# Turning the forget logits half a unit further ahead in a linear-attention stage

## Chip, cores and metric

The kernel runs on one core of one Trainium2 chip. The metric is the device time of one execution in microseconds; the median of several runs is quoted.

## What is computed

A gated linear attention feeds a capacity-limited mixture of experts and that a second network. Only the first stage is touched:

```python
f = 1.0 / (1.0 + np.exp(-f_logit))            # q, k, v, f_logit: (4, 8, 768, 48)
state = np.zeros((B, H, D, D))
for t in range(S):
    state = f[:, :, t, :, None] * state + np.einsum('bhd,bhe->bhde', k[:, :, t], v[:, :, t])
    y[:, :, t] = np.einsum('bhd,bhde->bhe', q[:, :, t], state)
```

The 3072 rows of y (384 wide) are then routed to 8 experts of 384 rows each, and go through w1, w2, w_in and w_out.

## The kernel before, in words

**Units.** The sequence is cut into 6 tiles of 128 steps for each of 4 batches: 24 units, numbered n = 4 * tile + batch. The function `units` writes the first four out, runs tiles 1 to 4 in a hardware loop whose body holds four units, and writes the last four out. A flag `more` is true in units 0 to 21 (there is a unit n + 2 to prepare), and `more_state(tt)` is true in all tiles but the last. Each engine has its own function `unit`, so each engine's order of work is written by hand, and semaphores tie them together.

**Mathematics of a unit.** The 8 heads are handled in 4 pairs, with channels on the partitions. f, k and q are loaded with the steps on the partitions and turned by TensorE (four 128 x 128 transposes each, `turn`, line 1434) into PSUM banks fT_ps, kT_ps, qT_ps. ScalarE takes e_x = exp(-f) (line 817) and den = e_x + 1 (line 821), both in `exp(n)`. VectorE's scan `products` (line 1038) gives the running product grow = 1 / decay. ScalarE's `decays` takes the logarithm (line 827) and the exponential of its negative (line 831, guess). GpSimd's `refine` makes decay of it in three steps (lines 706, 709, 714), and line 701 copies its last column. VectorE scales k by grow (`scale_k`, line 1044) and q by decay (`scale_q`, line 1049).

**TensorE's order in unit n.** Turn f(n+2) at the head (1482); the product A of scaled k and q (1494, in half-array tiles of 64 rows); turn scaled k back to kn (1505); turn k(n+2) (1508); turn q(n+1) (1510); `turn_y(n-1)`, which turns the output of the unit before and forms the gate's logits (1476); the product of state and q (1521); kn by v (1530, called kv here); and A by v (1537, called y). The last tile has no 1505 and 1530.

**ScalarE's order in unit n.** `exp(n+2)`; the copy of kn (874); `x_out(n-1)`, which waits for turn_y(n-1) (842, 845); `decays(n+2)`; the rounding of a weight chunk to its high part (852); the copy of y (865).

**VectorE's order in unit n.** The causal mask (1087), `products(n+2)`, `scale_k(n+2)`, `scale_q(n+1)`, the sum with the state (1106), the logits (1054), the state's decay (1112).

**GpSimd's order in unit n.** `refine(n+2)`, and from unit 4 on `split_chunk(n-4)`, which forms the low part of a weight chunk (line 733, w_low) and so frees its slot.

**SP's order.** SP issues all loads in one queue. In turn for each n from 4: f(n), k(n), q(n), v(n) (line 548), the store of x(n-5) (566), and the chunk n - 4 of the second network's weights (558, 561). The input buffers hold four units: f(n) waits until f(n-4) has been turned. A chunk with n >= 8 waits until the chunk four before it, which had its slot, has been split by GpSimd. So f(n+5) stands in the queue behind chunk n, and that one waits for the split of chunk n - 4, GpSimd's last work in unit n:

```python
for n in range(B, NT):
    load(n, "fkqv")
    if n > B:
        store_x(n - B - 1)
    for m in chunks_of(n):
        load_chunk(m)
```

For n = 22 and n = 23, `chunks_of` gives three chunks instead of one.

Of the kernel before, what the change touches and what calls it, by code (L numbers as in the profile page):

```python
# [15 lines left out]
B, H, S, D = 4, 8, 768, 48  # L16
DM = H * D
NTOK = B * S
NT = NTOK // P
# [39 lines left out]
def build(nc, q, k, v, f, wg, w1, w2, wi, wo, out):  # L59
    ctx = ExitStack()  # L60
    with ctx:
# [382 lines left out]
        def units(eng, body):  # L444
# [6 lines left out]
            for b in range(B):  # L451
                body((TT - 1) * B + b, TT - 1, b, b < B - 2)

        def start_of(n):

            return n if isinstance(n, int) else NT
# [18 lines left out]
        def more_state(tt):  # L475

            return not isinstance(tt, int) or tt < TT - 1

        def by_pair(ap):
            return ap.rearrange("p (g t) -> p g t", t=P)  # L480
# [331 lines left out]
        def _(act):  # L812
            def exp(n):
                act.wait_ge(f_turned, n + 1)
                if start_of(n) >= 1:
                    act.wait_ge(den_done, n)
                act.activation(e_x[:, :], fT_ps, ACT.Exp, scale=-1.0).then_inc(exp_done, 1)
                act.wait_ge(exp_done, n + 1)
                if start_of(n) >= 1:
                    act.wait_ge(grow_done, n)  # L820
                act.activation(den[:, :, 1:], by_pair(e_x[:, :]), ACT.Copy, bias=1.0).then_inc(den_done, 1)

            def decays(n):
                act.wait_ge(grow_done, n + 1)
                if start_of(n) >= 1:
                    act.wait_ge(guess_done, n)
                act.activation(by_pair(lnr[:, :]), grow[:, :, 1:], ACT.Ln).then_inc(ln_done, 1)
                act.wait_ge(ln_done, n + 1)
                if start_of(n) >= 1:
                    act.wait_ge(decay_done, n)  # L830
                act.activation(guess[:, :], lnr[:, :], ACT.Exp, scale=-1.0).then_inc(guess_done, 1)

            act.preload_act_table_set("natural_log_exp_and_others")
            for n in range(2):
                exp(n)
                decays(n)

            def x_out(n, tt, b):
                act.wait_ge(x_ready, n + 1)
                if start_of(n) >= 2:  # L840
                    act.wait_ge(l_copied, n - 1)
                act.copy(l_part[:, b % 2, :, :], x_ps[:, :, 2 * D:PAIR_OUT]).then_inc(l_parted, 1)
                if start_of(n) >= B:
                    act.wait_ge(x_stored[b], 16 * tt)
                act.copy(x_nat[:, b, :].rearrange("p (g c) -> p g c", c=2 * D), x_ps[:, :, 0:2 * D]).then_inc(x_copied, 1)
# [8 lines left out]
            def chunks_round(n, tt, b):  # L854
                if not isinstance(n, int):
                    chunk_round(n - B, b, tt)
                else:
                    for m in chunks_of(n):
                        chunk_round(m, slot_of(m), sum(slot_of(i) == slot_of(m) for i in range(m + 1)))

            def y_out(n, b):
                act.wait_ge(y_ready, n + 1)
                if start_of(n) >= 2:
                    act.wait_ge(x_ready, n - 1)
                act.copy(yT[:, b % 2, :], yT_ps).then_inc(yT_copied, 1)

            def unit(n, tt, b, more):
                if more:
                    exp(n + 2)
                if more_state(tt):  # L870
                    act.wait_ge(kn_ready, n + 1)
                    if start_of(n) >= 1:
                        act.wait_ge(kv_ready, n)
                    act.copy(kn[:, :], kn_ps).then_inc(kn_copied, 1)
                opening = isinstance(n, int) and n == 0
                if opening:
                    y_out(n, b)
                if start_of(n) >= 1:
                    x_out(n - 1, tt - (b == 0), (b - 1) % B)
                if more:  # L880
                    decays(n + 2)
                if not opening:
                    chunks_round(n, tt, b)
                    y_out(n, b)
            units(act, unit)
            go = steep_flag(act)
            x_out(NT - 1, TT - 1, B - 1)
# [536 lines left out]
        def _(pe):  # L1424
# [12 lines left out]
            def turn_f(n, tt, b):  # L1437
                if start_of(n) >= 1:
                    pe.wait_ge(exp_done, n)
                turn(n, tt, b, f_in, fT_ps, loaded_f, f_turned)  # L1440
# [6 lines left out]
            def turn_q(n, tt, b):  # L1447
                if start_of(n) >= 1:
                    pe.wait_ge(q_scaled, n)
                turn(n, tt, b, q_in, qT_ps, loaded_q, q_turned)  # L1450

            def busy(count):
                for i in range(count):
                    pe.matmul(p4[:, P * (i % 4):P * (i % 4) + P], ident[:, :], ident[:, :], start=True, stop=True)
# [23 lines left out]

            def unit(n, tt, b, more):
                i = b % 2  # L1480
                if more:
                    turn_f(n + 2, tt + b // 2, (b + 2) % B)
                if isinstance(n, int) and n == 0:
                    busy(BUSY[2])
                    pe.wait_ge(pads_done, 7)
                pe.wait_ge(q_scaled, n + 1)
                pe.wait_ge(k_scaled, n + 1)
                if start_of(n) >= 1:
                    pe.wait_ge(masked, n)
                pe.sem_inc(passed, 1)  # L1490
                for g in range(PAIRS):
                    for j in range(2):
                        r = slice(HALF * j, HALF * j + HALF)
                        last = pe.matmul(a_ps[j][:, P * g:P * g + P], k_sc[r, i, P * g:P * g + P], q_sc[r, i, P * g:P * g + P],  # L1494
                                         start=True, stop=True)
                last.then_inc(a_ready, 1)
                if not more_state(tt) and b == B - 1:
                    pe.wait_ge(steep_rows, 1)
                    pe.wait_ge(exp_done, NT)
                    pe.matmul(p0[:, 0:1], ones[:, :], steep_sum[:, :], start=True, stop=True).then_inc(steep_summed, 1)  # L1500
                if more_state(tt):
                    if start_of(n) >= 1:
                        pe.wait_ge(kv_added, n)
                    for g in range(PAIRS):
                        last = pe.transpose(kn_ps[:, P * g:P * g + P], k_sc[:, i, P * g:P * g + P], ident[:, :])  # L1505
                    last.then_inc(kn_ready, 1)
                if more:
                    turn_k(n + 2, tt + b // 2, (b + 2) % B)
                if more or b < B - 1:
                    turn_q(n + 1, tt + (b + 1) // B, (b + 1) % B)  # L1510
                if start_of(n) >= 1:
                    turn_y(n - 1, 1 - i)
                if start_of(n) >= B:
                    pe.wait_ge(state_done, n - B + 1)
                if start_of(n) >= 1:
                    pe.wait_ge(yT_copied, n)
                pe.sem_inc(passed, 1)
                for h in range(H):
                    g, j = h // 2, h % 2
                    r = slice(HALF * j, HALF * j + HALF)  # L1520
                    last = pe.matmul(yT_ps[r, P * g:P * g + P], state[r, b, g, :], q_sc[r, i, P * g:P * g + P],  # L1521
                                     start=(g == 0), stop=False, skip_group_check=True)
                last.then_inc(y_init, 1)
                pe.wait_ge(loaded_v[b], 16 * (tt + 1))
                if more_state(tt):
                    pe.wait_ge(kn_copied, n + 1)
                    pe.sem_inc(passed, 1)
                    for h in range(H):
                        g, j = h // 2, h % 2
                        last = pe.matmul(kv_ps[HALF * j:HALF * j + HALF, g, :], kn[:, P * g + HALF * j:P * g + HALF * j + HALF],  # L1530
                                         v_in[:, b, h, :], start=True, stop=True)
                    last.then_inc(kv_ready, 1)
                pe.wait_ge(masked, n + 1)
                pe.sem_inc(passed, 1)
                for h in range(H):
                    g, j = h // 2, h % 2
                    last = pe.matmul(yT_ps[HALF * j:HALF * j + D, P * g:P * g + P], v_in[:, b, h, :], a_sb[:, i, j, g, :],  # L1537
                                     start=False, stop=(g == PAIRS - 1), skip_group_check=True)
                last.then_inc(y_ready, 1)
# [306 lines left out]
```

## Time and profile before

| | |
|---|---|
| median of 3 runs | 825.39 us (825.09 to 825.79) |
| the profiled execution | 825.6 us |
| its span, first to last instruction | 823.8 us |
| mean granted clock of TensorE | 0.994 |
| TensorE matmuls busy | 798.7 us, 97% |
| VectorE, ScalarE, GpSimd busy | 356.1, 318.4, 330.3 us |

The profile shows one execution. Times are microseconds from the first instruction. A timeline row gives the start, the duration, the engine, the line of the kernel, the operation, what it writes and reads, and the number of instructions merged in it; in brackets, the idle time of the engine just before it, and whom it waited for. The engines are PE (TensorE's matmuls), PEld (its weight loads), DVE (VectorE), ACT (ScalarE), POOL (GpSimd) and SPq (SyncE's queue of transfers). Ends of matmuls are modelled, so successive starts are the safer measure.

### The profile page before, as it was taken

The numbers are of one execution on the slowest core, as the hardware profiler recorded it, in microseconds if no ns is written. First come the engines' busy times: TensorE is split into PE (matmuls) and PEld (weight loads), VectorE is DVE, ScalarE is ACT, GpSimd is POOL, SyncE is SP. The second block draws the span as 40 slices with busy tenths as digits, with TensorE's granted clock in tenths as the row PEclk, the third lists the DMA queues.
The fourth block names the chain that finished last, engine by engine and source line by source line (L and its number), as shares of the span: only waits on it lengthen the run. The fifth ranks groups of instructions, "written<-read, shape, count | busy, mean of one in ns | idle before, by whom it ended". The sixth has DMA issues, their size and how long they took to land.

```text
span 823.8 us, 15023 instructions
## 1 busy us (share of the span) xinstructions
PE 798.7 (97%) x5785; PEld 762.1 (93%) x5785; DVE 356.1 (43%) x653; ACT 318.4 (39%) x626; POOL 330.3 (40%) x247
## 2 busy tenths in 40 slices
PE   7999999986999999999999999999999999999996
PEld 6888888844999999999999999999999999999996
DVE  7888888565234324323431343144224323331332
ACT  4666777612133323322332333144223323331332
POOL 3778888955144216223602441153216024401001
PEclk9999999998999999999999999999999999999999
DMA  9999999643122012210221030122102210200000
GB/s 153 181 192 194 190 196 193 151 164 107 31 70 84 29 29 78 78 58 0 77 76 57 21 132 10 48 76 76 53 4 76 76 57 0 76 0 29 1 0 29
DMA packets 126801, 64.97 MB, mean 79 GB/s; under 512 B 102448, under 2 KB 119856, under 8 KB 126768
## 3 DMA queue, kind: packets, MB, share of 16 engines
q1 hardware_dynamic: 123696, 55.09, 30.3%
q0 software_dynamic: 3072, 9.44, 3.6%
q8 instruction: 21, 0.34, 0.2%
q14 instruction: 12, 0.10, 0.0%
HBM read 55.07 MB, written 9.44 MB: 78 GB/s over the span
## 4 chain that ended last, share of the span: by engine, by line
PE 93%; DVE 3%; issue 1%; ACT 1%; DMA 1%; POOL 0%; POOLq 0%; DVEq 0%; ACTq 0%
PE psum L1710 24%; PE psum L1712 24%; PE psum L1711 24%; PE psum L1434 4%; PE psum L1494 3%; PE psum L1521 3%; PE psum L1476 2%; PE psum L1537 2%; PE psum L1530 1%; PE psum L1505 1%; PE psum L1721 1%; PE psum L1429 1%; DVE yl L1407 1%; ACT yh L980 0%; DMA f_in<-in_f_logit_dram 0%
## 5 line engine op out<-in xcount | busy, mean ns | idle before, releaser
L1413 DVE SCALAR_TENSOR_TENSOR psum<-rg,psum 128x384 f32<-128x384 f32 x128 | 72.0, 562 | 155.0 <-ACT rg L984 155.0
L984 ACT ACTIVATE rg<-psum,three 128x384 f32<-128x384 f32 x128 | 74.4, 582 | 152.8 <-PE psum L1712 152.8
L1710 PE MATMUL psum<-yh,w_high 128*128 128x384 f32 x384 | 130.6, 340 | 0.8
L1710 PE MATMUL psum<-w_high,gh 128*128 128x384 f32 x384 | 128.4, 334 | 0.3 <-DVE gl L1416 0.3
L1712 PE MATMUL psum<-yh,w_low 128*128 128x384 f32 x384 | 128.5, 335 | 0.0
L1711 PE MATMUL psum<-yl,w_high 128*128 128x384 f32 x384 | 128.4, 334 | 0.0
L1712 PE MATMUL psum<-w_high,gl 128*128 128x384 f32 x384 | 128.3, 334 | 0.0
L1711 PE MATMUL psum<-w_low,gh 128*128 128x384 f32 x384 | 128.3, 334 | 0.0
L806 POOL DMA_INDIRECT out_dram<-ys,ids x24 | 24.0, 1001 | 251.3 <-ACT ys L999 246.4
L1403 DVE SCALAR_TENSOR_TENSOR hl<-psum,hh 128x384 fp32r<-128x384 f32 x64 | 35.7, 557 | 164.8 <-ACT hh L974 164.8
L1416 DVE SCALAR_TENSOR_TENSOR gl<-psum,gh 128x384 fp32r<-128x384 f32 x128 | 71.4, 557 | 72.5 <-ACT gh L988 72.5
L988 ACT ACTIVATE gh<-psum 128x384 fp32r<-128x384 f32 x128 | 63.1, 493 | 81.5 <-DVE psum L1413 81.5
L974 ACT ACTIVATE hh<-psum 128x384 fp32r<-128x384 f32 x64 | 31.5, 492 | 144.8 <-PE psum L1712 144.8
L748 POOL CAST w1h<-raw 128x3072 fp32r<-128x3072 f32 (+1 forms) x13 | 22.9, 1764 | 136.0 <-PE psum L1712 128.2
L1710 PEld LDWEIGHTS psum<-yh,w_high 128*128 128x128 f32 x384 | 72.1, 188 | 4.3 <-DVE yl L1407 3.4
L1710 PEld LDWEIGHTS psum<-w_high,gh 128*128 128x128 f32 x384 | 72.1, 188 | 0.6 <-DVE gl L1416 0.6
L1711 PEld LDWEIGHTS psum<-yl,w_high 128*128 128x128 f32 x384 | 72.2, 188 | 0.0
L1711 PEld LDWEIGHTS psum<-w_low,gh 128*128 128x128 f32 x384 | 72.1, 188 | 0.0
L1712 PEld LDWEIGHTS psum<-w_high,gl 128*128 128x128 f32 x384 | 72.1, 188 | 0.0
L1712 PEld LDWEIGHTS psum<-yh,w_low 128*128 128x128 f32 x384 | 72.1, 188 | 0.0
L1710 PE MATMUL psum<-xh,w1h 128*128 128x384 f32 (+2 forms) x198 | 65.8, 332 | 0.4 <-DVE xl L1397 0.2
L1712 PE MATMUL psum<-xh,w1l 128*128 128x384 f32 (+2 forms) x198 | 65.5, 331 | 0.0
(194 smaller groups left out, 1504.2 us busy)
## 6 DMA issues: line engine op xcount, KB each, us to landing
raw<-in_moe_w_dram SPq DMA_DIRECT2D x15, 1536.0 KB, 6.5
f_in<-in_f_logit_dram SPq DMA_DIRECT2D x24, 192.0 KB, 4.8
k_in<-in_k_dram SPq DMA_DIRECT2D x24, 192.0 KB, 5.3
q_in<-in_q_dram SPq DMA_DIRECT2D x24, 192.0 KB, 5.8
v_in<-in_v_dram SPq DMA_DIRECT2D x24, 192.0 KB, 4.6
x_rows<-x_nat SPq DMA_DIRECT2D x24, 192.0 KB, 3.9
raw<-in_moe_w_in_dram SPq DMA_DIRECT2D x12, 256.0 KB, 4.2
raw<-in_moe_w_out_dram SPq DMA_DIRECT2D x12, 256.0 KB, 3.2
```

The lines of the kernel that those rows point to most:

```text
L974: act.activation(hh[:, j % 2, :], banks[j % 2][:, 0:CAP], ACT.Relu).then_inc(hh_done, 1)
L984: act.activation(rg[:, j % 2, :], banks[j % 3][:, 0:CAP], ACT.Relu, bias=three[:, 0:1]).then_inc(r_done, 1)
L988: act.mul(gh[:, j % 3, :], banks[j % 3][:, 0:CAP], 1.0 / 6.0).then_inc(gh_done, 1)
L1403: dve.scalar_tensor_tensor(out=hl[:, j % 2, :], in0=banks[j % 2][:, 0:CAP], scalar=0.0, in1=hh[:, j % 2, :].bitcast(F32), op0=ALU.max, op1 ...
L1413: dve.scalar_tensor_tensor(out=bank, in0=rg[:, j % 2, :], scalar=6.0, in1=bank, op0=ALU.min, op1=ALU.mult).then_inc(gg_done, 1)
L1416: dve.scalar_tensor_tensor(out=gl[:, j % 3, :], in0=bank, scalar=1.0 / 6.0, in1=gh[:, j % 3, :].bitcast(F32), op0=ALU.mult, op1=ALU.subtra ...
L1434: last = pe.transpose(dst[:, P * g:P * g + P], src[:, b, 2 * g:2 * g + 2, :].rearrange("p a b -> p (a b)"), ident[:, :])
L1494: last = pe.matmul(a_ps[j][:, P * g:P * g + P], k_sc[r, i, P * g:P * g + P], q_sc[r, i, P * g:P * g + P], start=True, stop=True)
L1521: last = pe.matmul(yT_ps[r, P * g:P * g + P], state[r, b, g, :], q_sc[r, i, P * g:P * g + P], start=(g == 0), stop=False, skip_group_check ...
L1710: pe.matmul(bank, high, rhs_high, start=start, stop=False)
L1711: pe.matmul(bank, high, rhs_low, start=False, stop=False)
L1712: return pe.matmul(bank, low, rhs_high, start=False, stop=stop)
```

## The change

From unit 3 on, the turn of f(n+3) is done in unit n, behind the turn of q(n+1) and ahead of turn_y(n-1). Before, it was done as the head of unit n + 1. Units 0 to 3 keep the old head as well, so unit 3 turns f(5) at its head and f(6) in its middle. On ScalarE `exp` is parted in two: the exponential of f(n+3) comes behind the copy of kn and ahead of x_out(n-1), and the sum with one (`add_one`) comes behind `decays(n+2)`. Nothing is added to or taken from the computation; SP, VectorE and GpSimd keep their orders.

```diff
+        def behind(n):
+            return isinstance(n, int) and n < B
+        def ahead(n):
+            return not isinstance(n, int) or B - 1 <= n < NT - 3
...
             def exp(n):
...
                 act.activation(e_x[:, :], fT_ps, ACT.Exp, scale=-1.0).then_inc(exp_done, 1)
+
+            def add_one(n):
                 act.wait_ge(exp_done, n + 1)
...
             for n in range(2):
                 exp(n)
+                add_one(n)
                 decays(n)
...
             def unit(n, tt, b, more):
-                if more:
+                if behind(n):
                     exp(n + 2)
+                    add_one(n + 2)
                 if more_state(tt):
...
                     act.copy(kn[:, :], kn_ps).then_inc(kn_copied, 1)
+                if ahead(n):
+                    exp(n + 3)
...
                     x_out(n - 1, tt - (b == 0), (b - 1) % B)
                 if more:
                     decays(n + 2)
+                if ahead(n):
+                    add_one(n + 3)
                 if not opening:
...
             def unit(n, tt, b, more):
                 i = b % 2
-                if more:
+                if behind(n):
                     turn_f(n + 2, tt + b // 2, (b + 2) % B)
...
                     turn_q(n + 1, tt + (b + 1) // B, (b + 1) % B)
+                if ahead(n):
+                    turn_f(n + 3, tt + (b + 3) // B, (b + 3) % B)
                 if start_of(n) >= 1:
                     turn_y(n - 1, 1 - i)
```

## Rows read from the trace of the kernel before

**Rows 1.** The page's chain that ended last, by engine.

```profile
PE 93%; DVE 3%; issue 1%; ACT 1%; DMA 1%; POOL 0%; POOLq 0%; DVEq 0%; ACTq 0%
```

**Rows 2.** Timeline of TensorE, units 10 and 11.

```profile
80.78 1.04 PE L1476 MATMUL psum<-turn_gate,yT 128*128 128x104 f32 x8
...
83.27 1.04 PE L1537 MATMUL psum<-a_sb,v_in 128*48 128x128 f32 x16
84.25 0.66 PE L1434 MATMUL psum<-ident,f_in 128*128 128x128 f32 x4
84.83 1.16 PE L1494 MATMUL psum<-q_sc,k_sc 64*128 64x128 f32 x16
...
86.86 0.60 PE L1434 MATMUL psum<-ident,q_in 128*128 128x128 f32 x4
87.30 1.04 PE L1476 MATMUL psum<-turn_gate,yT 128*128 128x104 f32 x8
```

**Rows 3.** Timeline of TensorE, units 4, 18, 20, 22 and 23.

```profile
41.72 1.04 PE L1476 MATMUL psum<-turn_gate,yT 128*128 128x104 f32 x8
...
132.86 1.04 PE L1476 MATMUL psum<-turn_gate,yT 128*128 128x104 f32 x8
...
145.45 1.04 PE L1476 MATMUL psum<-turn_gate,yT 128*128 128x104 f32 x8
...
154.47 1.16 PE L1494 MATMUL psum<-q_sc,k_sc 64*128 64x128 f32 x16 [0.34 <-DVE q_sc L1049]
...
158.04 1.08 PE L1537 MATMUL psum<-a_sb,v_in 128*48 128x128 f32 x16
159.05 1.16 PE L1494 MATMUL psum<-q_sc,k_sc 64*128 64x128 f32 x16
```

**Rows 4.** Timeline of GpSimd, its work of unit 10.

```profile
85.92 1.28 POOL L714 TENSOR_TENSOR decay<-guess,error 128x512 f32<-128x512 f32 x1 [0.23 <-POOL error L709]
...
88.42 1.27 POOL L733 TENSOR_TENSOR w_low<-raw,w_high 128x512 f32 x1
```

**Rows 5.** Timeline of SP's queue: f(7), the chunk ahead of f(15), f(15), f(23).

```profile
38.08 0.68 SPq L548 DMA_DIRECT2D f_in<-in_f_logit_dram  x1
...
89.72 0.34 SPq L558 DMA_DIRECT2D raw<-in_moe_w_in_dram  x1
90.10 0.43 SPq L548 DMA_DIRECT2D f_in<-in_f_logit_dram  x1
...
143.31 0.51 SPq L548 DMA_DIRECT2D f_in<-in_f_logit_dram  x1
```

**Rows 6.** Waits of SP's queue from 100 to 140 us: total, times, longest.

```profile
SPq L561 <- POOL w_low L733: 7.5, 6, 1.7
```

**Rows 7.** Landing of the loads of f issued at 37-100, 100-140 and 143 us.

```profile
DMA to landing us min/median/max: 4.7/5.0/5.5
...
DMA to landing us min/median/max: 3.8/4.0/4.1
...
DMA to landing us min/median/max: 4.9/4.9/4.9
```

**Rows 8.** Timeline of ScalarE, unit 10.

```profile
81.86 0.19 ACT L842 COPY l_part<-psum 128x32 f32<-128x32 f32 x1 [1.16 <-PE psum L1476]
...
82.99 0.63 ACT L831 ACTIVATE guess<-lnr 128x512 f32<-128x512 f32 x1
```

**Rows 9.** The chain of waits at the kernel's start: start, duration, what.

```profile
0.81 3.33 DMA f_in<-in_f_logit_dram
4.14 0.14 issue
```

**Rows 10.** Timeline of VectorE, the scan of unit 11.

```profile
87.25 1.22 DVE L1038 TENSOR_TENSOR_SCAN grow<-den,cap 128x516 f32<-128x516 f32 x1
```

**Rows 11.** Timeline of GpSimd and VectorE, unit 21.

```profile
150.57 1.27 POOL L714 TENSOR_TENSOR decay<-guess,error 128x512 f32<-128x512 f32 x1
...
151.45 1.48 DVE L1038 TENSOR_TENSOR_SCAN grow<-den,cap 128x516 f32<-128x516 f32 x1
```

## The prediction, made before the result was known

> **What bounds the kernel now.** I began with the page's chain of waits: TensorE's matmuls carry 93% of it [rows 1]. The change sits in the attention stage of 24 units, so I read that stage as a timeline, one engine at a time. I write X(n) for the start of unit n's output product (L1476) and A(n) for the start of its first product (L1494). TensorE runs unit after unit with no gap: X(10) is 80.78 and X(11) is 87.30 [rows 2], and from X(4) = 41.72 to X(18) = 132.86 it is 91.14 / 14 = 6.51 us a unit [rows 3]. It is the bound from unit 4 to unit 21; every other engine waits for it somewhere.
>
> The change moves a turn of f, and a turn needs its load. So the second thing to read is who releases the loads. SP's queue is one file, and the f of unit n+5 stands behind a weight chunk whose slot must first be split by GpSimd in unit n. In unit 10 the split w_low ends at 88.42 + 1.27 = 89.69, the chunk is issued at 89.72 and f(15) at 90.10 [rows 4, 5]. In the second half all six chunks waited for that split [rows 6]. f(15) is thus issued D = 90.10 - 80.78 = 9.32 us behind X(10). It lands 4.7 to 5.5 us later in the first half, 3.8 to 4.1 in the second; f(23), with three chunks ahead of it, takes 4.9 [rows 7].
>
> **TensorE's own part.** Four turns of f at a unit's head take 84.83 - 84.25 = 0.58 us; four of q in the middle take 87.30 - 86.86 = 0.44 [rows 2]. The 0.14 between them is the passage from whole-array turns to the half-array product A. It goes with the head, if y straight to A costs no more than y to f: the one place without a turn shows 159.05 - 158.04 = 1.01 us for y and that passage [rows 3], against 84.25 - 83.27 = 0.98 ahead of a turn [rows 2]. Heads go in units 4 to 21 and middles come in units 3 to 20, 18 each: 18 x 0.14 = 2.5 us less work on the engine that is the bound. The Trainium skill, "TensorEngine Tiling (Array Packing)", section "Key Properties", says that changing the tiling mode drains the engine; by it alone the change is a gain.
>
> **ScalarE's part: nothing.** The exponential now starts at about X + 0.1 and takes 0.6; ScalarE was idle for 1.16 us ahead of the logit copy at X + 1.08 [rows 8], so it fits. The sum with one (0.63) goes behind guess, which ends at 82.99 + 0.63 = 83.62, X + 2.84. The y copy follows the end of y at X + 3.5 today and slides to about X + 4.1, behind the sum and the chunk's rounding. It is needed at X(n+1), over 5.9 us behind X. Were that cover gone, each unit would pay 0.5. The scan on VectorE gets its input earlier but stands behind the mask, so gains nothing.
>
> **The wait that comes.** The turn of f(n+3) now stands in unit n, 87.30 - 84.83 = 2.47 behind A: where X stands today [rows 2]. Until now it stood at the head of unit n+1, 84.25 - 80.78 = 3.5 us later. Take f(15): landed at 90.10 + 4.7 = 94.8, and TensorE would want it in unit 12 at X(12) = 80.78 + 2 x 6.51 = 93.8. It is 1.0 us late, before any gain makes TensorE earlier. All of f(9) to f(22) are issued about 9.3 behind their X, and two units take 13.02: with landings of 5.5 down to 3.8 they are late by 1.8 down to 0.1 us. Behind the waiting turn stands everything of TensorE. On ScalarE the exponential waits with it, and behind it x_out and decays(n+2); their guess feeds GpSimd's refine and then its split, and the split releases the next load. So this is a loop and not a stall paid once:
>
> X(n+2) = X(n) + D + landing + 0.14 (from landing to the first turn, as with f(0) [rows 9]) + 0.44.
>
> **D in the new order.** Guess ends at X + 2.84 as before, and decay on GpSimd ends at 85.92 + 1.28 = 87.20, X + 6.42 [rows 4]. A(n+1) comes 0.58 earlier after X, as the head is gone, and so the scan would start at X + 5.9 instead of 87.25 - 80.78 = 6.47 [rows 10]. There it meets decay. Unit 21 shows this meeting: decay ran from 150.57 to 151.84, the scan from 151.45 took 1.48 instead of 1.22 and ended 1.09 behind decay [rows 11, 10]. So: scan ends at X + 7.5, the small copy that stands in its shadow too, the split at X + 8.8, the f issue at X + 9.2. The bounds: 8.75 if the scan needn't wait (8.75 = 9.32 less 0.58), 9.32 as today. I take 9.2, since unit 21 is the same meeting. The queue's load is lighter at a longer period, so I take 4.8 of landing in the first half (shortest row 4.7, median 5.0) and 4.0 in the second. Bounds: 5.5 and 3.3 (f(0)'s own, on an empty queue [rows 9]).
>
> The rounds, on the even units, which carry f(7), f(9), ... f(23):
> - X(4): f(7) is issued at 38.08 by a queue that waits for nothing in these units; 38.08 + 4.7 + 0.58 = 43.4, against 41.72 today [rows 3, 5, 7]: 1.6 late.
> - four rounds to X(12), of 9.2 + 4.8 + 0.58 = 14.58: 58.3. (Today two units take 13.02.)
> - three rounds to X(18), of 9.2 + 4.0 + 0.58 = 13.78: 41.3.
> - X(20): f(23) has two more chunks ahead: it is issued at 143.31, 10.45 behind X(18) = 132.86 [rows 3, 5], 1.1 over D. 9.2 + 1.1 + 4.9 + 0.58 = 15.8.
>
> 43.4 + 58.3 + 41.3 + 15.8 = 158.8; today X(20) is 145.45 [rows 3]: 13.3 us later. The even and the odd units run side by side, both at about 7.3, so neither hides the other.
>
> **Behind unit 20** the missing head of unit 21 gives nothing: A(22) waits for q_sc, 154.47 - 145.45 = 9.02 behind X(20) [rows 3], through decay, scan and two scalings, and decay hangs on X(20). Routing and experts start when attention ends; they shift whole.
>
> Sum: the profiled execution is 825.6 (span 823.8), 0.2 above the median of 825.39. 825.6 + 13.3 = 838.9, less 0.2: **838.7 us**.
>
> Of the landing, "DMA: Bandwidth & Descriptors" of the Trainium skill, section "Anatomy of one DMA", has a fit for GpSimd's queue: 2.0 us and the bytes at 436 GB/s. An estimate from it for 192 KB is 2.45 us, with which f(15) would be there at 92.6 and no turn would wait. This trace has 3.8 to 5.5 on SP's queue [rows 7], and the trace decides.
>
> **The rivals.**
> - *Loads arrive in time; faster.* Place: the f turn in each unit's middle; price: none. It decides where issue plus landing plus 0.14 is under X(n) of today. Then only the 2.5 us remain: 825.4 - 2.5 = 822.9. For it: TensorE is the bound and does less. Against: not one of f(9) to f(22) lands early enough, by 0.1 to 1.8. It would need landings over 1 us shorter, or GpSimd's split a microsecond sooner. Chance 0.12.
> - *Late, but paid once.* If issue times stayed where they are, only f(23) would count: 143.31 + 4.9 + 0.58 = 148.8 for X(20), 3.3 late: 828.7. Against: guess depends on x_out in ScalarE's order. Chance 0.10.
> - *The loop without the meeting of scan and decay:* D = 8.75, eight rounds x 0.45 = 3.6 less: 835.1. Chance 0.20.
> - *No change (within 0.2%, 1.7 us, about what a measurement tells from none):* gain and stalls cancel. 0.03.
> - *Worse:* a second wait in the loop, as VectorE's state update holding up GpSimd's refine, of 0.5 us in each of 8 rounds: 842.7 and over. 0.05.
> - The forecast: 0.50.
>
> **Range.** From the bounds: with D at 8.75 and landings 4.7 and 3.3, 838.7 - 3.6 - 2.5 = 832.6; with 9.32 and 5.5 and 4.1, 838.7 + 1.0 + 3.1 = 842.8. Taken down to the case that is paid once: 828.0 to 843.0, which leaves out 0.12 + 0.03 + 0.05. Faster 0.12, same 0.03, slower 0.85 (0.50 + 0.20 + 0.10 + 0.05).
>
> **What would show it.** Right: in the waits, TensorE's L1434 waits for the DMA of f_in in nearly every unit, ahead of X and nowhere else, some 16 us in all (13.3 and the heads saved); two units take about 14.6 us in the first half and 13.8 in the second; f issues stay 9.2 behind X; y to A takes 1.0 us; in SP's waits w_low stands as the releaser; routing and experts take as long as before. Wrong: units of 6.37 us with no wait (the first rival), X steps of 6.4 with one wait at unit 20 (the second), scans of 1.2 us that end over 0.3 us sooner behind X (the third).

## The result, and the profile after

The changed kernel takes 841.86 us (median of 4 runs, 840.07 to 842.41) against 825.34 us before: a ratio of 1.0196, 95% interval 1.0184 to 1.0209, so 16.5 us slower. The prediction was 838.7 us, 13.3 slower, with a range of 828.0 to 843.0. The profiled execution took 841.63 us with a span of 839.9, that of before 825.6 with 823.8.

Line numbers have moved: the turns are L1450 (before: L1434), A is L1510, the output product L1492, the scan L1054, decay L722, w_low L741, the loads L556.

TensorE's waits from 20 to 185 us (columns: engine, its line, what it waited for, total us, times, longest):

```profile
PE psum L1450 <- DMA f_in<-in_f_logit_dram: 12.4, 14, 3.5
PE psum L1510 <- DVE q_sc L1065: 1.1, 1, 1.1
```

And those of SP's queue, from 0 to 150 us:

```profile
SPq L569 <- POOL w_low L741: 10.4, 6, 2.0
SPq L566 <- POOL w_low L741: 10.0, 7, 1.7
```

The first view names the new wait: 14 of the turns of f waited for their own load (18 stand in the middle of a unit). Before, no turn waited for a load from unit 4 on. The second names who held the loads back: 13 chunks that waited for GpSimd's split. That wait is not new. Before the change, in the same 150 us:

```profile
SPq L561 <- POOL w_low L733: 9.0, 7, 1.7
SPq L558 <- POOL w_low L733: 3.0, 5, 0.7
```

Twelve chunks waited then, 12.0 us in all, and it cost TensorE nothing, since f was in time all the same. What is new is that a late f now holds up the split that releases the next one. Now unit 10 and the passage to unit 11, one row from each station of the loop (the answer to [rows 2, 4, 5, 8, 10]):

```profile
87.21 1.04 PE L1492 MATMUL psum<-turn_gate,yT 128*128 128x104 f32 x8
...
89.41 0.63 ACT L841 ACTIVATE guess<-lnr 128x512 f32<-128x512 f32 x1
...
92.35 1.28 POOL L722 TENSOR_TENSOR decay<-guess,error 128x512 f32<-128x512 f32 x1 [0.23 <-POOL error L717]
...
93.09 1.63 DVE L1054 TENSOR_TENSOR_SCAN grow<-den,cap 128x516 f32<-128x516 f32 x1
...
94.09 0.63 PE L1450 MATMUL psum<-ident,f_in 128*128 128x128 f32 x4 [0.79 <-DMA f_in<-in_f_logit_dram]
94.55 1.04 PE L1492 MATMUL psum<-turn_gate,yT 128*128 128x104 f32 x8
94.66 1.27 POOL L741 TENSOR_TENSOR w_low<-raw,w_high 128x512 f32 x1
...
95.96 0.34 SPq L566 DMA_DIRECT2D raw<-in_moe_w_in_dram  x1
96.35 0.44 SPq L556 DMA_DIRECT2D f_in<-in_f_logit_dram  x1
```

Read it as a chain. X(10) is 87.21. Guess ends at 90.04, decay at 93.63. The scan, for which VectorE was free once the mask was done at about 93.1, is shown with 1.63 us instead of 1.22: it was held until decay was done, and ended at 94.72. That is 1.09 behind decay's end, as in unit 21 before the change [rows 11]. The split ends at 95.93, the chunk goes at 95.96, f(15) at 96.35. That is D = 96.35 - 87.21 = 9.14 us; the forecast took 9.2. The turn in unit 11, for f(14), meanwhile waits for a load issued at 88.92 by the same chain one unit earlier. Landings (the last line of the view of f_in's loads, issued at 37 to 104 us and at 104 to 145 us):

```profile
DMA to landing us min/median/max: 4.6/4.8/6.4
...
DMA to landing us min/median/max: 3.9/3.9/4.0
```

Stage by stage, the starts of the output product against the forecast's rounds: X(4) 43.68 (forecast 43.4), X(12) 101.53 (101.7), X(18) 142.78 (143.0), X(20) 159.25 (158.8). Up to there the sum held within half a microsecond. Behind X(20) it did not. The row of A(21) before the change comes first, then the same stretch after it:

```profile
149.03 1.16 PE L1494 MATMUL psum<-q_sc,k_sc 64*128 64x128 f32 x16
```

```profile
158.37 1.09 PE L1450 MATMUL psum<-ident,f_in 128*128 128x128 f32 x4 [3.48 <-DMA f_in<-in_f_logit_dram]
159.25 1.87 PE L1492 MATMUL psum<-turn_gate,yT 128*128 128x104 f32 x8
161.05 1.97 PE L1539 MATMUL psum<-q_sc,state 64*64 64x128 f32 x16
162.95 1.37 PE L1555 MATMUL psum<-a_sb,v_in 128*48 128x128 f32 x16
164.25 1.16 PE L1510 MATMUL psum<-q_sc,k_sc 64*128 64x128 f32 x16
...
170.46 1.16 PE L1510 MATMUL psum<-q_sc,k_sc 64*128 64x128 f32 x16 [1.11 <-DVE q_sc L1065]
```

From X(20) to A(21) it takes 164.25 - 159.25 = 5.0 us, where before it took 149.03 - 145.45 = 3.58 with a turn of f in it (0.58), so 3.0 without. The turns themselves take 159.25 - 158.37 = 0.88 instead of 0.44. The windows of this stretch, first of 5 us and then some of 1 us (columns: window, length, busy time and count of PE, PEld, DVE, ACT and POOL, the granted share of TensorE's clock, DMA share, GB/s) say why:

```profile
155.00:160.00 5.00, 1.63 (x8) 1.66 (x9) 2.87 (x4) 0.51 (x1) 2.63 (x3) 0.68 1.34 193
160.00:165.00 5.00, 5.00 (x50) 4.29 (x51) 0.21 (x1) 3.42 (x8) 1.80 (x2) 0.64 0.30 88
...
155.00:156.00 1.00, 0.00 (x0) 0.00 (x0) 1.00 (x2) 0.00 (x0) 0.84 (x2) 1.00 1.07 249
157.00:158.00 1.00, 0.00 (x0) 0.00 (x0) 0.97 (x2) 0.00 (x0) 0.79 (x1) 0.50 1.40 164
162.00:163.00 1.00, 1.00 (x12) 0.67 (x10) 0.00 (x0) 0.97 (x3) 0.01 (x1) 0.50 0.00 0
164.00:165.00 1.00, 1.00 (x18) 0.81 (x16) 0.00 (x0) 0.59 (x1) 0.80 (x2) 1.00 0.06 16
```

TensorE had been idle for 3.5 us, and in the two long windows it was granted 0.68 and 0.64 on average. The short ones show a drop within the wait from 1.00 to 0.50, the lower of the two levels (1.2 GHz), which lasted to between 163 and 164 us: the turns of f, the output product and the product with the state ran at it.

### The profile page after: what moved, and what is told of

Same layout as the page of the kernel before. It is cut to its first block, busy times and chain, and to the rows that moved or that the text cites. A ratio compares the mean times of both kernels' runs of the same rounds, so it can differ in the third digit from the quotient of the medians.

```text
span 839.9 us, 15027 instructions
## 1 busy us (share of the span) xinstructions
PE 802.2 (96%) x5785; PEld 764.9 (91%) x5785; DVE 362.8 (43%) x653; ACT 315.2 (38%) x626; POOL 326.6 (39%) x247
## 4 chain that ended last, share of the span: by engine, by line
PE 77%; POOL 9%; issue 6%; DVE 3%; DMA 2%; SPq 2%; ACT 1%; POOLq 1%; DVEq 0%; ACTq 0%
PE psum L1728 24%; PE psum L1730 23%; PE psum L1729 23%; POOL decay L722 2%; POOL w_low L741 2%; POOL error L714 2%; DMA f_in<-in_f_logit_dram 2%; SPq L556 1%; POOL error L717 1%; PE psum L1492 1%; PE psum L1739 1%; PE psum L1445 1%; PE psum L1510 1%; PE psum L1450 1%; PE psum L1539 1%
```

## The experiments

Theory 1 is the forecast's: lateness of f goes round a loop (split, chunk, f's load, turn, guess, decay, split). The rivals: ScalarE's new order costs the time; the DMA engines' rate sets the period; each load is late once and hands nothing on; f is late for its place in the queue and not for the split.

**e1: f ahead of the store and the chunk.**

```diff
-                load(n, "fkqv")
+                load(n, "kqv" if n > B else "fkqv")
+                if n + 1 < NT:
+                    load(n + 1, "f")
                 if n > B:
                     store_x(n - B - 1)
```

> The changed kernel, but SP issues f(n+1) right behind v(n), ahead of the store and of the chunk that waits for GpSimd's split. Theory 1 (a loop through the load of f: split on GpSimd, chunk, f, turn, guess, split): f(n+5) is issued about 6.5 us behind X(n) instead of 9.0, lands by X + 11, and no turn waits; units of 6.37 us, X(20) some 2.5 us before that of the kernel before, 822 to 824 us. Theory 2 (ScalarE's new order, the exponential ahead of x_out and the sum behind decays, costs the time): the order of loads matters little, 838 to 842 us. Theory 3 (the DMA engines can't carry more per unit): the wait moves to k, q or v, 832 to 842 us.

Measured: 824.23 us, ratio 0.9986 (0.9977 to 0.9995) to the kernel before. The whole 16.5 us and a little more are gone by moving one load in a queue, with the changed orders of TensorE and ScalarE in place. That rules out theory 2 (ScalarE's order) as the main cause. It is 0.2 above theory 1's band, and X(20), expected 2.5 us ahead of the kernel before, is at 145.46 in the profiled execution (825.44 us), the same as its 145.45. Two turns still waited, in units 5 and 6, 0.64 and 1.37 us, where SP's queue issues without a pause. From unit 8 a unit took 6.36 us.

**e2: the same order of loads in the kernel before.**

> The kernel before with the same earlier issue of f. All three theories: 825.4 us within 0.5, as f has been in time there by 2 us; if it were faster by 2 us, then what e1 gains would not be the change's.  If k or q come late for being issued behind f, slower.

Measured: 825.26 us, ratio 1.0001 (0.9992 to 1.0010). The order of loads alone is worth nothing there, as all three theories had it; so e1's gain over it is the change's own, once the load is in time.

**e3: TensorE's order alone.** Told as an edit of the changed kernel:

```diff
             def unit(n, tt, b, more):
-                if behind(n):
+                if more:
                     exp(n + 2)
-                    add_one(n + 2)
...
-                if ahead(n):
-                    exp(n + 3)
...
-                if ahead(n):
-                    add_one(n + 3)
```

with the sum back inside `exp`.

> TensorE's order as changed, ScalarE's order as before the change (exponential and sum of n+2 together at the head of its unit). Theory 1: the loop goes through TensorE's order alone (the turn stands ahead of turn_y, x_out waits for that), so 841 to 843 us. Theory 2: near 825 us or under.

Measured: 840.30 us, ratio 1.0176 (1.0160 to 1.0191). TensorE's move brings 15 of the 16.5 us. By the medians ScalarE's new order is worth the other 1.5 us, but the two intervals overlap and the profiled execution of e3 took 842.41, more than that of the changed kernel; so whether it costs anything is not shown. X(20) is 159.98 here, no earlier than in the changed kernel.

**e4: the last f turned at its old place.**

```diff
         def behind(n):
-            return isinstance(n, int) and n < B
+            return isinstance(n, int) and (n < B or n == NT - 3)
         def ahead(n):
-            return not isinstance(n, int) or B - 1 <= n < NT - 3
+            return not isinstance(n, int) or B - 1 <= n < NT - 4
```

> The changed kernel, but the last f (23) is turned at the head of unit 21 as before. Theory 1: the 3.5 us of wait for f(23) in unit 20 go, and with them the two microseconds that the stretch at the lower clock cost and 0.8 us of the collision in unit 21, while one head (0.15) comes back: 841.9 - 3.5 - 2.0 - 0.7 = 835.7 us, 834.5 to 837.5. Theory 2: 841 to 843 us, since the ScalarE order is as in the changed kernel in all units but one.

Measured: 835.78 us, ratio 1.0136 (1.0120 to 1.0151). X(20) is 155.26, 4.0 earlier, and X(21) follows 5.61 behind it, as before the change (151.06 - 145.45), instead of 7.03. So some 6 of the 16.5 us were f(23)'s, as expected.

**e5: f behind k, the loop's dose.** A fixed lateness is added to every load of f, to see how much of it comes back in a round.

```diff
-                load(n, "fkqv")
+                load(n, "kfqv")
```

> The changed kernel with one swap in SP's queue: k(n) is issued ahead of f(n), so f some 0.6 us later in every unit. Theory 1 (a loop, each round as long as its parts): 0.6 us more in each of about 8 rounds of two units, 841.9 + 4.8 = 846.7 us, 845 to 848. Rival 1 (each load is late once, its lateness not handed on): 0.6 us more in all, 842.5. Rival 2 (the DMA engines' rate sets the period): the order of two equal loads changes nothing, 841.9.

Measured: 853.27 us, ratio 1.0342 (1.0313 to 1.0371): 11.4 us more, where theory 1 said 4.8 and the rivals 0.6 and nothing. The direction and the accumulation are the loop's; the size of one dose was wrong. The starts of the output product in units 12 and 14 of e5:

```profile
107.58 1.04 PE L1492 MATMUL psum<-turn_gate,yT 128*128 128x104 f32 x8
...
122.61 1.04 PE L1492 MATMUL psum<-turn_gate,yT 128*128 128x104 f32 x8
```

One round takes 122.61 - 107.58 = 15.03 us; the changed kernel took 115.24 - 101.53 = 13.71 for the same one. The dose was 1.3 us here. And the landings of f in e5, issued at 36 to 80 us and at 110 to 160 us:

```profile
DMA to landing us min/median/max: 5.2/5.6/6.3
...
DMA to landing us min/median/max: 4.5/4.6/5.3
```

A load of the same size 0.5 us ahead of it delays not only f's issue but its landing too, by 0.7 to 0.8 us (medians 4.8 and 3.9 in the changed kernel). 0.6 + 0.7 = 1.3. From X(4) to X(20), eight rounds, e5 takes 170.20 - 44.33 = 125.87 us and the changed kernel 115.57: 10.3 of the 11.4. The last four rounds grew by 1.2 to 1.3 each; the first four by between 0.3 and 2.0, and why these are uneven stays open.

**e6: TensorE kept busy in the wait for f(23).**

```diff
+                if isinstance(n, int) and n == NT - 4:
+                    pe.wait_ge(exp_done, n + 3)
+                    pe.wait_ge(rc, 22)
+                    fill(p0, 4 * P, 12)
                 if ahead(n):
                     turn_f(n + 3, tt + (b + 3) // B, (b + 3) % B)
```

> The changed kernel with 12 filling matmuls (bf16 ones, into f's bank before the turn overwrites it) in unit 20 between the turns of q and f(23), where TensorE waits 3.5 us. If the lower clock of that stretch costs what the rows say (5.0 us from X(20) to A(21) instead of 3.0, and the turns 0.88 instead of 0.44), X(20) to A(21) goes back to 3.0, the clock stays at 1.0 and the time is 841.9 - 2.4 = 839.5 us. If the slowness of that stretch is not the idle wait's doing, 841.9 or, with the filling in the way, more.

Measured: 839.99 us, ratio 1.0172 (1.0156 to 1.0187), 1.9 us less than the changed kernel; the intervals of the two just touch, and runs of the changed kernel alone differ by 2.3, so the rows have to carry it. The same two windows of e6:

```profile
155.00:160.00 5.00, 4.43 (x31) 2.66 (x28) 3.97 (x5) 0.00 (x0) 3.96 (x4) 1.00 1.27 237
160.00:165.00 5.00, 5.00 (x66) 4.42 (x65) 1.08 (x3) 3.83 (x8) 1.90 (x3) 1.00 0.76 144
```

The clock is 1.00 in both, and from X(20) = 159.92 to A(21) = 162.91 it is 3.0 us again. The fillings add 12 matmuls and take time off. So the lower clock followed from the idle wait. The rows of X(20), A(21) and A(22) in e6:

```profile
159.92 1.04 PE L1492 MATMUL psum<-turn_gate,yT 128*128 128x104 f32 x8
...
162.91 1.16 PE L1510 MATMUL psum<-q_sc,k_sc 64*128 64x128 f32 x16
...
168.79 1.16 PE L1510 MATMUL psum<-q_sc,k_sc 64*128 64x128 f32 x16 [0.79 <-DVE q_sc L1065]
```

**e7: f beside k.**

```diff
-                load(n, "fkqv")
+                if n == B:
+                    load(n, "f")
+                load(n, "k")
+                if n + 1 < NT:
+                    load(n + 1, "f")
+                load(n, "qv")
```

> The changed kernel with f(n+1) issued behind k(n), ahead of q(n) and v(n), which are needed one and two units later. In e1 f(8) and f(9) were still late by 0.6 and 1.4 us in units 5 and 6, where the queue is full. Theory 1: f(9) is issued 3 us sooner than in e1, no turn waits from unit 3 on, units of 6.36 us throughout, X(20) 2.5 us before that of the kernel before, 822.3 to 823.3 us. If the queue's rate in units 1 to 5 is the limit whatever the order: another load (q or v) is late there and the time is that of e1, 824.2.

Measured: 823.11 us (8 runs, 822.78 to 823.49), ratio 0.9972 (0.9962 to 0.9983): this beats both kernels. TensorE in units 9 and 10 of e7, where its turns are L1455:

```profile
73.53 1.04 PE L1497 MATMUL psum<-turn_gate,yT 128*128 128x104 f32 x8
...
76.02 1.05 PE L1560 MATMUL psum<-a_sb,v_in 128*48 128x128 f32 x16
77.00 1.16 PE L1515 MATMUL psum<-q_sc,k_sc 64*128 64x128 f32 x16
...
79.46 0.60 PE L1455 MATMUL psum<-ident,f_in 128*128 128x128 f32 x4
79.89 1.04 PE L1497 MATMUL psum<-turn_gate,yT 128*128 128x104 f32 x8
```

A unit is 79.89 - 73.53 = 6.36 us instead of 6.51. Y straight to A takes 0.98, and f in the middle takes 0.43. X(20) is 143.06, 2.4 us ahead of the kernel before. The DMA engines kept up with this shorter period from unit 3 to unit 20, so their rate was not the limit either.

**e8: the chunk one unit later.**

```diff
-                for m in chunks_of(n):
+                for m in chunks_of(n - 1):
                     load_chunk(m)
+            for m in chunks_of(NT - 1):
+                load_chunk(m)
```

> The changed kernel with SP's chunks one unit later in its queue: behind f, k, q, v of n and the store comes chunk n - 5, not n - 4. f(n+1) still stands behind a store and a chunk of 256 KB, but that chunk's slot was split a whole unit ago, so SP doesn't wait for GpSimd. Theory 1 (the loop is closed by GpSimd's split): the wait of SP for w_low goes, f(n+5) is issued some 6.5 us behind X(n) instead of 9.1, in time; 823 to 825 us. Rival (f is late because it stands behind the store and the chunk in the queue, whoever releases them): 839 to 842 us.

Measured: 826.22 us, ratio 1.0008 (0.9998 to 1.0017). 15.6 of the 16.5 us are gone though f still stands behind a store and a chunk. SP's waits of e8 from 0 to 150 us:

```profile
SPq L556 <- PE psum L1557: 9.0, 6, 1.7
SPq L556 <- PE psum L1452: 3.3, 6, 1.1
SPq L569 <- POOL w_low L743: 2.4, 1, 2.4
```

One wait for w_low instead of 13. So it is the split that closed the loop. The time is 1.2 us over the band: units 3 to 7 lost 2.9 us against e7 (X(8) 70.05 against 67.17), where the full queue and the place behind the chunk do make f late; from unit 9 the period is 6.36.

**e9: e5's swap in the kernel before.**

> The kernel before with the swap of e5 (k ahead of f), which cost the changed kernel 11.4 us: f lands 1.3 us later there. In the kernel before, f(n+2) is wanted 3.5 us later, at the head of the next unit, and is there 1.7 to 2.5 us ahead of it. Theory 1: the slack takes it, 825.3 to 826.3 us (f(9) is nearest the edge, 0.4 us ahead). If lateness of f costs without regard to slack: some 837 us.

Measured: 827.67 us, ratio 1.0029 (1.0019 to 1.0040), 2.3 us slower, so over theory 1's band by 1.4 but nowhere near 837. TensorE's waits of e9 from 20 to 160 us:

```profile
PE psum L1434 <- DMA f_in<-in_f_logit_dram: 3.5, 6, 1.2
```

The slack in the first half is thinner than I had worked out. A loss of 2.2 us had come by unit 9 (76.50 against 74.28 for its X) and stayed so to unit 20 (147.68 against 145.45). The profiled execution (829.19) then lost 1.2 more at the head of unit 21, where the turn of f(23) waited; the ten runs fall into six of 826.8 to 827.7 and four of 829.0 to 829.5, and whether that wait is the difference is not shown. The same swap cost 11.4 us where no slack was left.

## Why the prediction was right

**TensorE's own part: right.** 0.14 a unit; e7 measures 6.51 - 6.36 = 0.15, and y to A stays 0.98 without the turn between them.

**ScalarE's part, "nothing": neither borne out nor refuted.** The medians of e3 and the changed kernel differ by 1.6 us, within what their runs scatter. The account below reaches the whole difference without it.

**The wait that comes, and the loop: right.** The turns waited in units 3, 4, 6 to 13, 15, 16, 18 and 20; in the four others f was there, and two units together still took 13.4 us or more, where they took 13.0 before. Five runs bear on it. Taking f out from behind the split (e1, e7, e8) removes the loss, each in another way; a dose (e5) comes back once a round; and SP's order has no worth where f has slack (e2). What the waits' total shows (12.4 us) is less than the 16 I named. Idle time is counted from modelled ends of matmuls (four turns of q are shown with 0.60 us where the next start follows after 0.44), which makes each wait look shorter; that this is all of the difference is not shown. The starts are the measure.

**D in the new order: right.** 9.14 against 9.2, with the meeting of scan and decay in it. The Trainium skill, "SBUF — State Buffer", section "SBUF: two separate sides", says that a VectorE instruction with two SBUF inputs and a GpSimd one that reads SBUF share a pair of ports, which whoever starts first holds for the whole instruction. The rows agree: a scan shown with 1.63 us instead of 1.22 that ends 1.09 behind decay.

**The rounds: right, X(20) at 159.25 against 158.8.** The terms were 58.3 (57.85), 41.3 (41.25) and 15.8 (16.47). The last was 0.7 short: f(23) landed in 5.2 instead of 4.9, and its turns ran at the lower clock. The first term, X(4) at 43.4 (43.68), came out near by luck. It was worked out with f(7) issued at 38.08 and landing in 4.7. The rows of the changed kernel's f(7):

```profile
36.71 0.46 SPq L556 DMA_DIRECT2D f_in<-in_f_logit_dram  x1
...
DMA to landing us min/median/max: 6.4/6.4/6.4
```

It was issued 1.4 us sooner and landed 1.7 us slower, and the two errors cancel.

**Behind unit 20: the mis-sized term.** The prediction kept A(22) at "9.02 behind X(20)". It was 170.46 - 159.25 = 11.21 behind, 2.2 us more. Two things make it up. The 3.5 us of wait lowered TensorE's clock, which I had not reckoned with. A(21) came 5.0 behind X(20) instead of 3.58, and with it the mask, behind which VectorE's scan stands: the scan started 166.67 - 159.25 = 7.42 behind X(20) instead of 151.45 - 145.45 = 6.00, 1.4 later. And that delay let GpSimd's split slip in ahead of the scan in unit 21, for 0.8 more:

```profile
166.56 1.27 POOL L741 TENSOR_TENSOR w_low<-raw,w_high 128x512 fp32r<-128x512 f32 x1
166.67 2.25 DVE L1054 TENSOR_TENSOR_SCAN grow<-den,cap 128x516 f32<-128x516 f32 x1
```

The scan is shown with 2.25 us instead of 1.48 [rows 11], and ends 1.09 behind the split. e6 takes the wait's idleness away, and both with it: there A(22) is 168.79 - 159.92 = 8.87 behind X(20). How the 2.2 parts between the two is read from the rows alone. With 0.5 from X(20) and 2.2 from here, the 13.3 become 16.0, the difference of the two profiled executions (841.63 - 825.6). The median of the changed kernel lies another 0.2 above its profiled execution; before it lay 0.2 below. So the measured time lies within the range, but 2.2 of the 3.2 us by which it passes the forecast come from a term that the range did not contain.

**The rival "loads arrive in time; faster"** had its mechanism right, too, and its condition wrong: with the condition met by e7, 823.1 stands beside its 822.9.

## What to carry to other kernels

Before a consumer is moved ahead, follow its load back to the queue and write down who releases it, and how far behind its own cause. If that releaser hangs on the consumer, the lateness is paid once a round: here turns that came late by a microsecond or so, round after round, and a last one behind three chunks, made 16.5. The same move was a gain of 2.2 us once the load stood ahead of the item that waits for another engine, with each load placed in the queue by the unit that needs it.

## What the runs showed of the hardware

- In an idle wait of 3.5 us, in a stage where TensorE had been busy, the granted clock fell from 1.00 to 0.50 and stayed there to between 163 and 164 us, some 5 us behind the end of the wait at 158.37. From X(20) to A(21) that cost 2.0 us, and 0.4 in the turns of f. The shorter waits of the same kernel, up to 1.6 us in unit 6, left it at 1.00 (all windows of 20 us from 20 to 140).
- A scan on VectorE that meets an instruction of GpSimd is shown as busy while it waits: 1.39 to 1.75 us in units 4 to 20 and 2.25 in unit 21, where before the change it took 1.22 to 1.25 in units 4 to 20. In units 10 and 21 it ended 1.09 us behind the instruction that it had met.
- A load's landing time is not its own: the same 192 KB took 3.3 us on an empty queue, 4.8 and 3.9 behind a chunk (medians of the first and the second half of the stage), and 0.7 to 0.8 more with an equal load issued 0.5 us ahead of it.
